# Where the low halves of a transformed weight matrix are made: six on VectorE and two on GpSimd before the first slot

**Profile.** The page is one execution under the profiler, slowest core; times in us unless marked ns, Lnnn a source line. Parts: engine busy times, 40 slices in busy tenths (PEclk is TensorE's granted clock), DMA queues, the critical chain, the costliest instruction groups (busy, mean ns, idle before and its releaser), DMA issues.

```text
span 995.8 us, 11169 instructions
## 1 busy us (share of the span) xinstructions
PE 977.7 (98%) x4184; PEld 788.9 (79%) x4184; DVE 579.0 (58%) x951; ACT 425.3 (43%) x722; POOL 357.4 (36%) x328
## 2 busy tenths in 40 slices
PE   7989999999999999999999999999999999999998
PEld 3567888887778888888888888888888888888886
DVE  4678899886488888885343434343343434344333
ACT  4566667765367676665222222222222222222211
POOL 4479799865178787674010011001001100100000
PEclk9999999999999999999999999999999999999999
DMA  8512100100121211101001101010110101001001
GB/s 279 161 48 51 42 1 1 42 1 0 58 73 33 74 32 42 42 1 47 37 1 42 41 1 42 1 42 1 42 41 1 42 1 42 1 1 41 1 1 42
DMA packets 16998, 37.17 MB, mean 37 GB/s; under 512 B 3779, under 2 KB 11203, under 8 KB 16190
## 3 DMA queue, kind: packets, MB, share of 16 engines
q1 hardware_dynamic: 16944, 36.46, 10.9%
HBM read 24.10 MB, written 12.34 MB: 37 GB/s over the span
## 4 chain that ended last, share of the span: by engine, by line
PE 71%; DVE 0%; issue 0%
PE PS L408 24%; PE PS L407 24%; PE PS L409 24%; DVE y L805 0%; DVE a_sb L834 0%
## 5 line engine op out<-in xcount | busy, mean ns | idle before, releaser
L408 PE MATMUL PS<-g_hi,wo_lo 128*128 128x502 f32 x768 | 300.5, 391 | 0.0
L407 PE MATMUL PS<-g_lo,wo_hi 128*128 128x502 f32 x768 | 299.7, 390 | 0.4 <-issue 0.4
L409 PE MATMUL PS<-g_hi,wo_hi 128*128 128x502 f32 x768 | 299.5, 390 | 0.0
L1012 POOL TENSOR_TENSOR g_lo<-h,g_hi 128x502 fp32r<-128x502 f32 x192 | 248.8, 1318 | 106.2 <-ACT g_hi L655 105.5
L667 ACT ACTIVATE h<-PS 128x502 f32<-128x502 f32 x192 | 113.6, 592 | 381.1 <-PE PS L409 381.1
L860 DVE CAST g_hi<-h 128x502 fp32r<-128x502 f32 x192 | 80.6, 420 | 291.0 <-PE PS L409 291.0
L407 PEld LDWEIGHTS PS<-g_lo,wo_hi 128*128 128x128 f32 x768 | 145.0, 189 | 32.3 <-issue 0.8
L408 PEld LDWEIGHTS PS<-g_hi,wo_lo 128*128 128x128 f32 x768 | 145.0, 189 | 30.5
L409 PEld LDWEIGHTS PS<-g_hi,wo_hi 128*128 128x128 f32 x768 | 145.0, 189 | 29.9
L650 ACT ACTIVATE PS<-h,slope 128x502 f32<-128x502 f32 x192 | 123.8, 677 | 80.5 <-DVE h L842 80.5
L847 DVE SCALAR_TENSOR_TENSOR h<-PS,sign,h 128x502 f32<-128x502 f32 x192 | 133.3, 736 | 20.7 <-ACT PS L650 20.7
(11 more groups left out here) (101 smaller groups left out, 878.8 us busy)
## 6 DMA issues: line engine op xcount, KB each, us to landing
x_scratch<-y SPq DMA_DIRECT2D x12, 502.0 KB, 2.6
x_in<-x_scratch SPq DMA_DIRECT2D x6, 1004.0 KB, 4.7
out_dram<-y SPq DMA_DIRECT2D x12, 502.0 KB, 3.1
xin<-xfold_dram SPq DMA_DIRECT2D x4, 1032.0 KB, 8.2
stage<-w_out_dram SPq DMA_DIRECT2D x16, 256.0 KB, 2.7
w_raw<-w_in_dram SPq DMA_DIRECT2D x8, 256.0 KB, 8.9
stage<-w_in_dram SPq DMA_DIRECT2D x8, 256.0 KB, 4.0
xin<-xfold_dram SPq DMA_DIRECT2D x2, 975.6 KB
```

Source lines behind the costliest of these rows:

```text
L407: nc.tensor.matmul(dst, a_hi, b_lo, start=first, stop=False)
L408: nc.tensor.matmul(dst, a_lo, b_hi, start=False, stop=False)
L409: last = nc.tensor.matmul(dst, a_hi, b_hi, start=False, stop=final)
L1012: nc.gpsimd.tensor_tensor(g_lo[:, i, s, :], h[:, i, s, :], g_hi[:, i, s, :].bitcast(F32), ALU.subtract).then_inc(lo1_done, 1)
```

**Old kernel.**

| | before |
|---|---|
| time, median of 3 runs | 996.01 us (995.71 to 996.72) |
| profiled execution, its own time | 997.61 us |
| its span in the profile | 995.8 us |
| TensorE matmul busy | 977.7 us (98%) |
| VectorE busy | 579.0 us (58%) |
| ScalarE busy | 425.3 us (43%) |
| GpSimd busy | 357.4 us (36%) |
| mean granted TensorE clock | 0.998 of full speed |

**Computes.**

```python
X = np.fft.fft(np.fft.fft(x, axis=1), axis=2).real      # x: 2 x 3008 x 256
x = X.reshape(6016, 256)
h = x @ w_in1                                           # 256 -> 2048
g = np.maximum(h, 0.0) + alpha * np.minimum(h, 0.0)
x = g @ w_out1                                          # 2048 -> 256
h = x @ w_in2
return (h / (1 + np.exp(-h))) @ w_out2
```

**Change tried.** Before, VectorE makes the two halves of piece 0 between its folds of the second and the third x tile, and GpSimd the other six as chores of slots 0, 2, 4, 6, 8 and 10 of chunk 0. After, VectorE makes the six halves of pieces 0 to 2 behind the fold of the third tile, and GpSimd the two of piece 3 ahead of its first weight piece. The semaphores are renamed and TensorE's counts follow.

```diff
--- before.py
+++ after.py
@@ -186,7 +186,7 @@
         even_out, odd_out, cos_out = [sem(f"even_out_{k}") for k in "UV"], [sem(f"odd_out_{k}") for k in "UV"], sem("cos_out")
 
         G_done, G_raw_done, G_row_done = sem("G_done"), sem("G_raw_done"), sem("G_row_done")
-        G_hi_done, G_lo_first, G_lo_done = sem("G_hi_done"), sem("G_lo_first"), sem("G_lo_done")
+        G_hi_done, G_lo_dve, G_lo_pool = sem("G_hi_done"), sem("G_lo_dve"), sem("G_lo_pool")
         piece_hi, piece_lo = sem("piece_hi"), sem("piece_lo")
         uv_hi_done, uv_lo_done = sem("uv_hi_done"), sem("uv_lo_done")
         x3_hi_done, x3_lo_done = sem("x3_hi_done"), sem("x3_lo_done")
@@ -426,10 +426,10 @@
                     pe.wait_ge(g_done if was[0] == 1 else silu_done, halves(was[1], was[2], 1))
                 fs = slice(f * P, (f + 1) * P)
                 if kind == 1:
-                    if c == 0 and f == 0:
-                        pe.wait_ge(G_lo_first, 2)
-                    if c == 0 and f in (4, 8, 12):
-                        pe.wait_ge(G_lo_done, f // 2)
+                    if c == 0 and f in (0, 4, 8):
+                        pe.wait_ge(G_lo_dve, f // 2 + 2)
+                    if c == 0 and f == 12:
+                        pe.wait_ge(G_lo_pool, 2)
                     for q in range(2):
                         if f == 0:
                             pe.wait_ge(uv_lo_done, 2 * c + (q + 1))
@@ -755,11 +755,12 @@
                 nc.vector.tensor_tensor(eo[0:k, q, part], v[:, 0, part], v[:, 1, part], (ALU.add, ALU.subtract)[q]
                                         ).then_inc(eo_b_done, 1)
 
-            def G_split_lo_first():
+            def G_split_lo(n):
                 for r in range(2):
-                    dve.wait_ge(G_hi_done, r + 1)
-                    nc.vector.tensor_tensor(G_lo[:, r, 0:PIECE], w_raw[:, 0, r, :], G_hi[:, r, 0:PIECE].bitcast(F32),
-                                            ALU.subtract).then_inc(G_lo_first, 1)
+                    dve.wait_ge(G_hi_done, 2 * n + r + 1)
+                    ns = slice(n * PIECE, (n + 1) * PIECE)
+                    nc.vector.tensor_tensor(G_lo[:, r, ns], w_raw[:, n, r, :], G_hi[:, r, ns].bitcast(F32),
+                                            ALU.subtract).then_inc(G_lo_dve, 1)
 
             def odd_copy(b, q):
                 dve.wait_ge(cos_out, 2 * b + q + 1)
@@ -864,8 +865,9 @@
 
             fold(0)
             fold(1)
-            G_split_lo_first()
             fold(2)
+            for n in range(F // PIECE - 1):
+                G_split_lo(n)
             split_uv_lo(0, 0)
             odd_copy(0, 0)
             split_uv_lo(0, 1)
@@ -973,15 +975,16 @@
                 hi, lo, at_ = piece_target(n)
                 pool.wait_ge(piece_hi, n + 1)
                 if n == 0:
-                    pool.wait_ge(G_lo_first, 2)
+                    pool.wait_ge(G_lo_dve, 6)
                 nc.gpsimd.tensor_tensor(lo[:, at_:at_ + PIECE], stage[:, n % 4, :], hi[:, at_:at_ + PIECE].bitcast(F32),
                                         ALU.subtract).then_inc(piece_lo, 1)
 
-            def G_split_lo(n, r):
-                pool.wait_ge(G_hi_done, 2 * n + r + 1)
-                ns = slice(n * PIECE, (n + 1) * PIECE)
-                nc.gpsimd.tensor_tensor(G_lo[:, r, ns], w_raw[:, n, r, :], G_hi[:, r, ns].bitcast(F32),
-                                        ALU.subtract).then_inc(G_lo_done, 1)
+            def G_split_lo(n):
+                for r in range(2):
+                    pool.wait_ge(G_hi_done, 2 * n + r + 1)
+                    ns = slice(n * PIECE, (n + 1) * PIECE)
+                    nc.gpsimd.tensor_tensor(G_lo[:, r, ns], w_raw[:, n, r, :], G_hi[:, r, ns].bitcast(F32),
+                                            ALU.subtract).then_inc(G_lo_pool, 1)
 
             def split_x3_lo(c, n):
                 s, t = divmod(n, KT)
@@ -996,13 +999,12 @@
                 n = piece_at(c, f)
                 if n is not None:
                     split_piece_lo(n)
-                elif c == 0 and f in (0, 2, 4, 6, 8, 10):
-                    G_split_lo(f // 4 + 1, f // 2 % 2)
                 elif c in (0, 1) and (c, f) >= (0, 12) or c == 2 and f < 2:
                     next(fold_steps)
                 elif c == NC - 1 and f in (6, 8, 10, 12):
                     split_x3_lo(0, (f - 6) // 2)
 
+            G_split_lo(F // PIECE - 1)
             split_piece_lo(0)
             for c in range(NC):
                 for f in range(FT):
```

**Effect.** Change in run time: -0.56%.

| | before | after |
|---|---|---|
| time, median of 5 runs each | 996.36 us (995.71 to 996.85) | 990.85 us (989.98 to 991.66) |
| ratio, 95% interval | | 0.9944 (0.993 to 0.9959) |
| profiled execution, its own time | 997.61 us | 989.98 us |
| its span | 995.8 us | 988.2 us |
| TensorE busy | 977.7 us (98%) | 975.2 us (99%) |

The change makes the kernel faster: by 5.5 us in the medians, 4.1 to 7.0 us by the interval. The two profiled executions lie 7.6 us apart. Three landmarks show where: the first product of slot 0 on the transformed data (the first `uv` product), and ScalarE's first and second-last copies of an output tile `y`.

What follows compares the result with a forecast made beforehand. The prediction took the kernel to be bound by TensorE, 98% busy, held up in chunk 0 by waits for low halves of G. Removing 4.8 us of waits and 1.7 us of clock gave 996.0 - 6.5 = 989.5 us, range 987.8 to 991.8.

Steps and rivals of the forecast that it cites:

- The main cause: In chunk 0 of the first layer, TensorE waits three times, 4.8 us in all, for low halves GpSimd makes between slots.
- nothing was given back: After chunk 0, everything is bound by TensorE, so the time gained is kept.
- The sum: Chunk 0: 4.8 us of waits and 1.7 us of clock, 996.0 - 6.5 = 989.5 us.
- 4.8 us of waits: TensorE's three waits for low halves between 38 and 115 us, the longest 3.3 us, all to vanish.
- 1.7 us of clock: Behind the longest wait the granted clock averages 0.75 over 6.7 us, costing about 0.25 x 6.7 = 1.7 us.
- The start of the slots should move by at most a few tenths: Ahead of slot 0: VectorE's six halves, about 4.6 us, and GpSimd's two, about 2.6 us, fit into idle time.
- GpSimd's lighter load should keep up: Chunk 0 after slot 4's product: VectorE's slots of 3.6 to 4.3 us and GpSimd keep up with TensorE's 4.1 us.
- If the clock falls anyway, for the idle times that stay around 47 to 52 us: Case in chunk 0: the clock still falls, and the kernel takes about 991.2 us; no separate chance given.

**Why the prediction was right, and where its steps were off.**

The forecast was 989.5 us, in a range of 987.8 to 991.8; the kernel took 990.85 us against 996.36 us before.

**The main cause was named.** TensorE waited in chunk 0 for low halves of G that GpSimd made between its slots, and these waits are gone. In the traces chunk 0, counted from TensorE's first uv product to ScalarE's first output copy, shrank from 78.56 to 71.51 us, and the 871 us behind it stayed equal to 0.01 us, so nothing was given back. Of the 7.05 us, 3.47 lie at the longest wait, 1.61 in the stretch behind it, part of which had run at 1.2 instead of 2.4 GHz, and 1.96 in the rest, where the two shorter waits were. With only the two halves behind the longest wait put back into GpSimd's slots, TensorE waited 3.26 us there again, and chunk 0 took 75.04 us.

**The sum was about right.** It had 4.8 us of waits and 1.7 us of clock. Counted from product to product, the waits were worth 3.47 + 1.96 = 5.4 us, 0.6 us more than the idle column's 4.8 us. Most of that is because products that follow each other overlap (0.39 us long, 0.23 us apart), which one behind a pause does not: 0.16 us at each of three waits. The clock was worth 1.61 us in these two traces. That the total came out so well is partly luck: the traces give 7.05 us in chunk 0 less 0.57 us lost in front of it, 6.5 us like the sum, because the 0.6 us that the waits were worth beyond the count make up for a loss that the sum left out.

**"The start of the slots should move by at most a few tenths" was somewhat too low.** Leaving out that a table arrived 1.18 us earlier by DMA, the stretch in front of the first uv product got 0.57 us longer. VectorE's six halves were taken as 4.6 us and lasted 5.09 us, which still fitted. What did not fit was the first uv split: it took 1.56 instead of 0.68 us beside GpSimd's two halves, which themselves took 3.40 us instead of the assumed 2.6. With GpSimd's pair moved into slots 0 and 2, the split took 0.68 us and the loss was gone. The loss also hangs on when that table arrives: with six and two halves ahead of the slots it was 0.99 us when the products with the table began at 27.64 us, 0.57 us at 28.20 us and 0.04 us at 29.46 us. With the pair moved they began at 29.11 us, so only the length of the split, not all of the loss, is shown to be the pair's.

**"GpSimd's lighter load should keep up" was right, for a reason that the prediction did not know.** It was treated as room to spare; it is a condition of the gain. With every half made in time but GpSimd's six subtractions put back beside them, chunk 0 took 75.57 us. With the halves left on GpSimd and only made earlier, it took 75.65 us. In both, TensorE waited for no half; it waited 2.21 us before slot 8, for VectorE. One VectorE instruction, the split of uv in slot 5, had lasted 5.32 us and not 0.68. Both its operands are in SBUF, GpSimd was reading SBUF without a pause beside it, and it ended 0.55 us after GpSimd's run. When the added GpSimd work was six memsets instead, which read nothing, GpSimd was just as full up to slot 5 (4.00 of 4.00 us busy), the split took 0.67 us, and chunk 0 took 71.52 us. So the wait for the halves was hiding a second loss, worth 4.1 us of chunk 0 (75.57 against 71.51 us), where the longest wait and its half clock were worth 5.1 us. In the kernel before, TensorE's long wait made the later slots late, GpSimd caught up and paused for 3.05 us, and the split passed in 0.78 us. After the change it began in a GpSimd pause of 0.82 us and took 0.68 us. Taking the halves off GpSimd removed the first wait and kept the second from appearing.

What decides when a held split gets its turn stays open. Ahead of the slots of the changed kernel, the first uv split began beside the first of GpSimd's two halves, which followed each other at once (35.66 to 39.06 us), and ended inside the second, at 37.92 us.

The Trainium skill, "SBUF — State Buffer", section "Who interferes with whom", says that a VectorE instruction with two SBUF inputs contends with a GpSimd instruction that reads SBUF, and not with one that only writes it. The runs agree: 5.32 us beside reads, 0.67 us beside a memset.

**"If the clock falls anyway, for the idle times that stay around 47 to 52 us" did not come.** After the change the clock was at 1.00 between 40 and 100 us. Whether it falls behind a longer wait is not certain either: behind the 3.30 us wait of the kernel before it fell to 1.2 GHz for some 3 us, behind the 3.26 us wait of the traced execution with two late halves it did not, and behind the 2.21 us wait of the kernel with the load put back it fell. The mean granted clock was 0.996 to 0.999 in 32 further runs of the kernel before, 0.996 to 0.998 in eight of the ten runs of the kernel with two late halves, and 0.999 or 1.0 in all 13 runs of the three kernels without such waits (the changed one, the one with the pair moved, the one with the memsets). The Trainium skill, "TensorE: Matmul & The Clock Gate", section "What's actually happening", says that the gate's watching does not start with the kernel, so that the point of switching varies between runs; these traces fit that.

**What stays open.** The profiles lie 7.6 us apart, the medians of the timed runs 5.5 us. Of the profiles' 7.6 us, 1.18 us are a table that arrived earlier by DMA; the rest of the difference was not traced, since timed runs leave no trace. The interval, 4.1 to 7.0 us, holds the 6.5 us that the traces give without that table (7.05 - 0.57). The two shorter waits were not put back by themselves; their 1.96 us are read from the two traces.

**What to carry to other kernels.**

Before work is moved only to be in time, ask what the engine that made it does next. A wait can hide another: here making the halves earlier on the same engine brought 2.9 of 7.05 us of chunk 0, and making them elsewhere all of it. When GpSimd reads SBUF without a pause, look for the rare VectorE instruction with two SBUF operands, since here it was held for 5.32 us instead of 0.68. Read a gain from product to product at fixed landmarks and not from the idle column alone, which leaves out the restart and the clock.

**What the runs showed of the hardware.**

A VectorE subtraction of 128 x 502 with both operands in SBUF took 0.68 us alone and 5.32 us beside a run of GpSimd instructions that read two SBUF operands each and followed each other without a pause. It was held for the rest of one and through three more, and ended 0.55 us after the last. Beside a memset it took 0.67 us. Beside two GpSimd halves ahead of the slots, which also followed each other at once, it took 1.56 us and ended inside the second. VectorE's instructions in front of it, which read one operand from PSUM, kept their 0.63 to 0.73 us beside the same GpSimd work. Ahead of the slots both sides slowed: six VectorE halves took 5.09 us, against 1.54 us for two in the kernel before, while GpSimd's folding steps of 121 x 128 and 121 x 129 beside them took 0.75 to 0.91 us, against 0.41 to 0.46 us with VectorE idle.

The same length of TensorE idle time, 3.26 and 3.30 us, was followed by full clock once and by half clock once; 2.21 us was followed by half clock in both kernels that had such a wait.
